# Expert 0's weights split during the attention, and the turning and gating moved into the dense block

### What is the reference?

```python
def _attn_ref(r, k, v, w, u):
    for t in range(S):
        kt, vt, rt, wt = (k[:, :, t], v[:, :, t], r[:, :, t], w[:, :, t])
        cur = np.einsum('bhd,bhe->bhde', u[None] * kt, vt)
        y[:, :, t] = np.einsum('bhd,bhde->bhe', rt, state + cur)
        state = wt[:, :, :, None] * state + np.einsum('bhd,bhe->bhde', kt, vt)

def _moe_ref(x, w_gate, w1, w2):        # N, D, E, F = 1536, 384, 8, 1024
    logits = x @ w_gate
    logits = logits - logits.max()
    P = np.exp(logits)
    for _ in range(8):
        P /= P.sum(1, keepdims=True) + 1e-09
        P /= P.sum(0, keepdims=True) + 1e-09
        P *= N / E
    for e in range(E):
        h = np.maximum(x @ w1[e], 0.0)
        ye = h @ w2[e]
        out += P[:, e:e + 1] * ye

x = _attn_ref(**attn)                   # turned to tokens x channels
x = _moe_ref(x, w_gate, w1, w2)
y = _moe2_ref(x, expert_emb, tau, w1, w2)   # top-1 routing by cosine similarity
```

### What was edited?

The high pieces of expert 0's weights are made by ScalarE at the end of pairs 2 to 6 of the attention, the low ones by GpSimd in pairs 3 to 7 (13 pieces) and by VectorE in the last pair (3 pieces). `to_channels` is gone: turning and gating stand in the dense block's expert 0, between the first three `hidden` steps, with banks of `acc` and `hid` as targets. The gate's high and low parts stand side by side in one operand of 16 columns, so that 6 matmuls take the place of 9 for each 512 tokens, and a product with two stacked identities adds the halves while it turns the logits back to tokens. The Sinkhorn iteration starts two steps later; so the first group's four tiles are copied without their factor, and ScalarE multiplies them with it in steps 12 to 15. The zeroing of the result is dropped, and the loads of expert 1's weights are issued from the start of the dense block, as soon as expert 0's are split.

```diff
@@ -61,6 +61,9 @@
         def sem(name):
             return ctx.enter_context(nc.semaphore(name))
 
+        PIECES = split_pieces(WPC)
+        NP = len(PIECES)
+        turns = {j: PIECES[3 * (j - 2):3 * (j - 1) if j < 6 else None] for j in range(2, 7)}
         two = range(2)
...
+            def low_pieces(pieces):
+                for c, m, a, b in pieces:
+                    pool.wait_ge(s_whi0, c + 1)
+                    pool.tensor_tensor(lo[m][:, a:b], raw[m][:, a:b], hi[m][:, a:b].bitcast(F32), ALU.subtract).then_inc(s_wlo0, 1)
+
...
                 pool.tensor_tensor(blocks(k_tile), blocks(k_blk[q]), coef(coef_k, 1), ALU.mult).then_inc(s_ktile, 1)
+                if j >= 3:
+                    low_pieces(PIECES[2 * j - 6:2 * j - 5])
                 if j >= 2:
@@ -210,7 +220,10 @@
                 scaled(j)
                 if j + 1 < PAIRS:
                     receiver_keys(j + 1)
+                if j >= 3:
+                    low_pieces(PIECES[2 * j - 5:2 * j - 4])
                 current_values(j)
+            low_pieces(PIECES[2 * PAIRS - 6:NP - 3])
 
         @block.scalar
+            def high_pieces(j):
+                for c, m, a, b in turns.get(j, []):
+                    act.wait_ge(s_raw[m], 16)
+                    act.activation(hi[m][:, a:b], raw[m][:, a:b], ACT.Copy).then_inc(s_whi0, 1)
+
@@ -268,6 +286,7 @@
                 halves(j)
                 divided(j, 1)
                 diagonal(j)
+                high_pieces(j)
...
                     masked(i, 1)
+                if i == PAIRS - 1:
+                    low_pieces(PIECES[NP - 3:NP - 2])
                 if back:
                     outputs(i, 0)
+                if i == PAIRS - 1:
+                    low_pieces(PIECES[NP - 2:NP])
@@ -518,102 +546,7 @@
                   src[one].rearrange("o (k p) n -> p (o k) n", p=P)).then_inc(done, 16)
 
 
-def to_channels(nc, x_tok, w_gate, ident, x_hi, x_lo, logits, row_max, raw, hi, lo, s_raw):
-
...
         s_wlo = sem("d_wlo")
-        s_zero = sem("d_zero")
+        s_xturn, s_xhi, s_xlo = sem("x_turned"), sem("x_high"), sem("x_low")
+        s_gsplit, s_lrow, s_lcopy = sem("x_gate_split"), sem("x_line_done"), sem("x_line_copied")
+        s_log, s_rowmax, s_scaled = sem("x_logits"), sem("x_row_max"), sem("x_scaled")
+        gate_parts = ctx.enter_context(nc.sbuf_tensor("gate_parts", [P, KD, 2 * E], F32R))
+        both = ctx.enter_context(nc.sbuf_tensor("both", [2 * E, E], F32))
+        gate_rows = ctx.enter_context(nc.sbuf_tensor("gate_rows", [2 * E, N], F32))
...
         STEPS = 8
-        ROOT_AT, NORM_AT = SINK + 1, SINK + 3
+        LATE = 2
+        ROOT_AT, NORM_AT = SINK + 1 + LATE, SINK + 3 + LATE
+        SCALE_AT = SINK + LATE + 2
+        jobs = [(k, g) for g in range(NG) for k in range(KD)]
         e_row = ctx.enter_context(nc.sbuf_tensor("e_row", [E, DM], F32))
...
+        x_turn = acc + hid[1:3] + acc[0:3]
...
         def _(sp):
+            sp.wait_ge(s_wlo0, NP)
             load_expert(sp, w1, w2, 1, raw, s_raw)
-            pool.memset(out[:, :, 0:DM], 0.0).then_inc(s_zero, 1)
...
 
+            def channels():
+                for n, (k, g) in enumerate(jobs):
+                    act.wait_ge(s_xturn, n + 1)
+                    act.activation(x_hi[:, k, g * GRP:(g + 1) * GRP], x_turn[n][:, :], ACT.Copy).then_inc(s_xhi, 1)
+
+            def lines():
+                for g in range(NG):
+                    act.wait_ge(s_lrow, g + 1)
+                    act.activation(gate_rows[:, g * GRP:(g + 1) * GRP], acc[g][0:2 * E, :], ACT.Copy).then_inc(s_lcopy, 1)
+
             def expert(e, q, splits):
                 for st in range(FL):
                     n = e * FL + st
@@ -799,7 +751,14 @@
                     if not (isinstance(e, int) and n < HB):
                         act.wait_ge(s_used, n - HB + 1)
                     act.activation(h_hi[st % HB][:, :], hid[st % HB][:, :], ACT.Relu).then_inc(s_hhi, 1)
-                    if isinstance(e, int) and n == 0:
+                    if isinstance(e, int) and n == 1:
+                        lines()
+                    if isinstance(e, int) and SCALE_AT <= n < SCALE_AT + GT:
+                        act.wait_ge(s_step, STEPS * SINK)
+                        act.wait_ge(s_out, GT)
+                        act.activation(out[:, n - SCALE_AT, 0:DM], out[:, n - SCALE_AT, 0:DM], ACT.Copy,
+                                       scale=probs[:, n - SCALE_AT:n - SCALE_AT + 1]).then_inc(s_scaled, 1)
+                    if isinstance(e, int) and n == LATE:
                         act.wait_ge(s_neg, 1)
...
-            dve.tensor_scalar(neg_max[:, :], logits[:, max_at:max_at + 1], -1.0, None, ALU.mult).then_inc(s_neg, 1)
+            def channels():
+                dve.wait_ge(s_gate_in, 16)
+                dve.tensor_copy(gate_parts[:, :, 0:E], gate[:, :, :]).then_inc(s_gsplit, 1)
+                dve.tensor_tensor(both[:, :], ident[0:2 * E, 0:E], ident[0:2 * E, E:2 * E], ALU.add).then_inc(s_gsplit, 1)
+                dve.wait_ge(s_gsplit, 1)
+                dve.tensor_tensor(gate_parts[:, :, E:2 * E], gate[:, :, :], gate_parts[:, :, 0:E].bitcast(F32), ALU.subtract).then_inc(s_gsplit, 1)
+                for n, (k, g) in enumerate(jobs):
+                    dve.wait_ge(s_xhi, n + 1)
+                    dve.tensor_tensor(x_lo[:, k, g * GRP:(g + 1) * GRP], x_turn[n][:, :],
+                                      x_hi[:, k, g * GRP:(g + 1) * GRP].bitcast(F32), ALU.subtract).then_inc(s_xlo, 1)
+
+            def largest():
+                dve.wait_ge(s_turn, 1)
+                dve.tensor_reduce(line_max[:, :], logits[0:1, line_at:line_at + P], AX.X, ALU.max).then_inc(s_line, 1)
+                dve.wait_ge(s_bc, 1)
+                dve.tensor_scalar(neg_max[:, :], logits[:, max_at:max_at + 1], -1.0, None, ALU.mult).then_inc(s_neg, 1)
 
...
                                              ALU.max, ALU.subtract).then_inc(s_hlo, 1)
-                    if isinstance(e, int) and 1 <= st <= SINK:
-                        columns(st - 1)
-                    if isinstance(e, int) and st < SINK:
-                        rows_of(st)
+                    if isinstance(e, int) and st == LATE - 1:
+                        dve.wait_ge(s_log, 1)
+                        dve.tensor_reduce(row_max[:, :], logits[:, 0:TT * E], AX.X, ALU.max).then_inc(s_rowmax, 1)
+                    if isinstance(e, int) and st == LATE:
+                        largest()
+                    if isinstance(e, int) and 1 <= st - LATE <= SINK:
+                        columns(st - LATE - 1)
+                    if isinstance(e, int) and 0 <= st - LATE < SINK:
+                        rows_of(st - LATE)
...
                     if st % KF == 0 and st:
                         add(e, st // KF - 1)
                 add(e, NG - 1)
+                if isinstance(e, int):
+                    dve.wait_ge(s_scaled, GT)
...
+                    if isinstance(e, int) and e == 0:
+                        if g == 0:
+                            dve.tensor_copy(out[:, t, 0:DM], acc[j][:, 0:DM]).then_inc(s_out, 1)
+                        else:
+                            dve.tensor_scalar(out[:, t, 0:DM], acc[j][:, 0:DM], p, None, ALU.mult).then_inc(s_out, 1)
+                    else:
+                        dve.scalar_tensor_tensor(out[:, t, 0:DM], acc[j][:, 0:DM], p, out[:, t, 0:DM],
+                                                 ALU.mult, ALU.add).then_inc(s_out, 1)
 
             done = [0]
...
                     pe.wait_ge(s_wlo, e * NP)
-                if not (isinstance(e, int) and n < HB):
+                if isinstance(e, int) and n < HB:
+                    pe.wait_ge(s_xlo, (KD, 5, 6)[n])
+                else:
                     pe.wait_ge(s_hlo, n - HB + 1)
...
 
+            def turn_x(a, b):
+                for n in range(a, b):
+                    k, g = jobs[n]
+                    if n >= 6:
+                        pe.wait_ge(s_xlo, n - 5)
+                    for j in range(GT):
+                        mm = pe.transpose(x_turn[n][:, j * P:(j + 1) * P], out[:, g * GT + j, k * P:(k + 1) * P], ident[:, :])
+                    mm.then_inc(s_xturn, 1)
+
+            def gating():
+                pe.wait_ge(s_gsplit, 3)
+                for g in range(NG):
+                    pe.wait_ge(s_xlo, 7 + g)
+                    for k in range(KD):
+                        x = slice(g * GRP, (g + 1) * GRP)
+                        pe.matmul(acc[g][0:2 * E, :], gate_parts[:, k, :], x_hi[:, k, x], start=(k == 0), stop=False, skip_group_check=True)
+                        mm = pe.matmul(acc[g][0:E, :], gate_parts[:, k, 0:E], x_lo[:, k, x], start=False, stop=(k == KD - 1),
+                                       skip_group_check=True)
+                    mm.then_inc(s_lrow, 1)
+
+            def to_tokens():
+                for t in range(TT):
+                    if t % GT == 0:
```

(70 more changed lines are left out.)

### Where does the old version spend its time?

The page is one execution under the profiler, slowest core; times in us unless marked ns, Lnnn a source line. Parts: engine busy times, 40 slices in busy tenths (PEclk is TensorE's granted clock), DMA queues, the critical chain, the costliest instruction groups (busy, mean ns, idle before and its releaser), DMA issues. The chain is left out here.

```text
span 1154.1 us, 18312 instructions
## 1 busy us (share of the span) xinstructions
PE 1132.6 (98%) x6902; PEld 1014.3 (88%) x6902; DVE 483.7 (42%) x916; ACT 438.8 (38%) x918; POOL 235.0 (20%) x237
## 2 busy tenths in 40 slices
PE   8999999999999999999999999999999998999997
PEld 6887798999999989999998999999999887999996
DVE  6885552212222221222222122222212464999995
ACT  5675332122122212212221221222123484888884
POOL 5664421022012102201210220121022220111111
PEclk9999999999999999999999999999999999999999
DMA  8420703200500310050031005003000315999991
GB/s 306 138 91 3 263 20 122 71 1 1 192 1 1 126 68 1 1 192 1 1 129 65 1 1 193 1 1 110 1 1 1 137 50 200 380 367 362 360 348 58
DMA packets 61413, 125.86 MB, mean 109 GB/s; under 512 B 3081, under 2 KB 45742, under 8 KB 61344
## 3 DMA queue, kind: packets, MB, share of 16 engines
q1 hardware_dynamic: 59360, 120.11, 29.6%
q0 software_dynamic: 1984, 4.75, 1.1%
HBM read 100.83 MB, written 25.39 MB: 109 GB/s over the span
## 5 line engine op out<-in xcount | busy, mean ns | idle before, releaser
L938 DVE SCALAR_TENSOR_TENSOR h_lo<-hid,h_hi 128x512 fp32r<-128x512 f32 x168 | 116.2, 692 | 498.2 <-ACT h_hi L801 498.2
L801 ACT ACTIVATE h_hi<-hid 128x512 fp32r<-128x512 f32 x168 | 100.5, 598 | 545.0 <-PE hid L1096 545.0
L759 POOL TENSOR_TENSOR w_lo<-raw,w_hi 128x384 fp32r<-128x384 f32 x128 | 130.7, 1022 | 643.0 <-ACT w_hi L793 643.0
L1109 PE MATMUL acc<-w_hi,h_hi 128*128 128x384 f32 x736 | 249.7, 339 | 0.0
L1109 PE MATMUL acc<-w_hi,h_lo 128*128 128x384 f32 x736 | 249.4, 339 | 0.0
L1109 PE MATMUL acc<-w_lo,h_hi 128*128 128x384 f32 x736 | 248.7, 338 | 0.0
L1096 PE MATMUL hid<-x_hi,w_hi 128*128 128x512 f32 x576 | 227.3, 395 | 0.3 <-issue 0.3
L1096 PE MATMUL hid<-x_hi,w_lo 128*128 128x512 f32 x576 | 227.1, 394 | 0.0
L1096 PE MATMUL hid<-x_lo,w_hi 128*128 128x512 f32 x576 | 226.9, 394 | 0.0
L1109 PEld LDWEIGHTS acc<-w_lo,h_hi 128*128 128x128 f32 x736 | 138.1, 188 | 8.5
L1109 PEld LDWEIGHTS acc<-w_hi,h_hi 128*128 128x128 f32 x736 | 138.1, 188 | 7.7
(11 more groups left out here) (241 smaller groups left out, 1364.9 us busy)
## 6 DMA issues: line engine op xcount, KB each, us to landing
raw<-in_moe_w SPq DMA_DIRECT2D x54, 1536.0 KB, 8.6
rows<-filler SPq DMA_DIRECT2D x8, 2328.0 KB, 17.6
m_x<-rows SPq DMA_DIRECT2D x19, 194.0 KB, 4.5
w_pad<-in_w SPq DMA_DIRECT2D x8, 396.5 KB, 3.4
k_ch<-in_k SPq DMA_DIRECT2D x8, 384.0 KB, 3.2
r_ch<-in_r SPq DMA_DIRECT2D x8, 384.0 KB, 3.9
v_sb<-in_v SPq DMA_DIRECT2D x8, 288.0 KB, 4.5
out_y<-m_y,m_token POOLq DMA_INDIRECT x19, 6.4
```

The source lines that it names most:

```text
L759: pool.tensor_tensor(lo[q][m][:, a:b], raw[m][:, a:b], hi[q][m][:, a:b].bitcast(F32), ALU.subtract).then_inc(s_wlo, 1)
L801: act.activation(h_hi[st % HB][:, :], hid[st % HB][:, :], ACT.Relu).then_inc(s_hhi, 1)
L938: dve.scalar_tensor_tensor(h_lo[st % HB][:, :], hid[st % HB][:, :], 0.0, h_hi[st % HB][:, :].bitcast(F32), ALU.max, ALU.subtract).then_inc ...
L1109: mm = pe.matmul(acc[j][:, 0:DM], a[st % HB][:, j * P:(j + 1) * P], b[q][1][:, f * DM:(f + 1) * DM], start=(f == 0 and x == 0), stop=(f == ...
```

### How fast was the old version?

| what | value |
|---|---|
| median of 3 executions | 1155.69 us (1155.05 to 1156.6) |
| the profiled execution's own time | 1155.86 us |
| its span in the profile | 1154.1 us |
| TensorE (PE) busy | 1132.6 us, 98% of the span |
| VectorE (DVE) / ScalarE (ACT) / GpSimd (POOL) busy | 483.7 / 438.8 / 235.0 us |
| granted TensorE clock, mean | 0.997 of full speed |
| length of one pair of the attention (start to start) | 11.15 us |
| last matmul of the attention ends | 105.44 us |
| one high piece of expert 0's weights on ACT / low piece on POOL | 519 / 1027 ns, 16 and 11 of them |
| the twelve small transposes of the logits to tokens on PE | 118.84 to 120.00 us |
| a pass of Sinkhorn row sums on DVE (four operations) | 157.40 to 158.49 us |

### What was predicted before the run?

TensorE was taken to bound the kernel nearly everywhere. A gain of 5.8 us, less one wait of some 0.8 us, left net 5.0 us from 1155.7 us: forecast 1150.6 us, range 1148.6 to 1153.2.

### What happened to the run time?

New time over old: 0.9973, so close to no change.

The changed kernel took 1153.76 us (median of 13; 1151.72 to 1157.02), the kernel before 1155.91 us on the same chip (median of 13; 1154.68 to 1160.56). The ratio is 0.9973, with a 95% interval of 0.9963 to 0.9984: faster by about 3 us (the two medians alone are 2.2 us apart). The profiled executions have spans of 1154.1 us before and 1152.5 us after.

What follows compares the result with a forecast made beforehand.

Steps and rivals of the forecast that it cites:

- The stretch from the attention to the first outward step: TensorE between attention and first outward matmul: ends at 123.2 us against 129.0 before with third hidden step, gaining 5.8 us.
- the twelve small products at 1.1 us: Term of the sum to the first outward step: the twelve small matmuls on TensorE were put at 1.1 us.
- I expect the attention to stay at its length.: Attention: split pieces fit idle gaps, 2.50 us per pair on ScalarE, similar on GpSimd and VectorE, so no added length.
- TensorE should wait some 0.8 us once: Expert 0, step 8: a 1.1 us pass of row sums precedes VectorE's adds, so TensorE waits some 0.8 us once.
- Kept to the end because TensorE stays full.: From the first expert to the kernel's end: the net gain of 5.0 us is kept, as TensorE stays full.
- The rival: Split pieces fall on the attention's path, 16 high ones costing 8.3 us, giving 1159.0 us; slower by over 0.2%: 0.04.

### Why was the prediction right in direction and too good in size?

**The outcome.** The change made the kernel faster by about 3 us (ratio 0.9973, 0.9963 to 0.9984), where 5.0 us were forecast. On the 1155.7 us that the forecast started from, this ratio gives 1152.6 us, inside the stated range of 1148.6 to 1153.2; the measured median, 1153.76 us, lies just above it. (1155.7 less 5.0 is 1150.7; the forecast has 1150.6.)

The main cause that TensorE's path shows is that the splitting of expert 0's weights no longer holds up the way from the attention to the first expert. With that half of the change alone the kernel took 1153.10 us, against 1153.24 us with all of it and 1157.47 us for the kernel before in the same job. In the kernel before, five low pieces of VectorE stood ahead of the maximum that ends the turning block (timeline of VectorE):

```profile
118.28 3.30 DVE L611 TENSOR_TENSOR w_lo<-raw,w_hi 128x384 fp32r<-128x384 f32 x5 [1.89 <-ACT w_hi L586]
121.50 0.25 DVE L613 TENSOR_REDUCE row_max<-logits 128x1 f32<-128x96 f32 x1
```

TensorE waited 2.07 us for this block's end; with the split moved alone it waited 0.61 us, and the way from its first transpose to the first outward matmul took 18.14 us in place of 20.60. The other half, the merge of turning and gating into the dense block with the stacked gate, saved 2.3 us more (17.93 us with a third hidden step of 2.1 us in them), but gave it all back: 1.4 us to the half clock behind the small matmuls that turn the logits back to tokens, 0.8 us to one wait for VectorE and some 0.9 us at the jumps of the expert loop. The small matmuls are its largest cost: with transposes there instead, and all else as in the change, the kernel took 1149.60 us.

**What the path does not explain.** In its two profiles the changed kernel is only 0.06 and 0.73 us ahead of the kernel before in the last expert, but its spans are 1.6 and 2.5 us shorter. The rest is one fall of the clock, which only the kernel before had, at 952 us; the same 22 filler matmuls, before and then after:

```profile
953.13 6.68 PE L1224 MATMUL hid<-filler,ident 128*128 128x256 f32 x22
```

```profile
952.73 5.00 PE L1251 MATMUL hid<-filler,ident 128*128 128x256 f32 x22
```

The other executions point the same way: the mean granted clock of the kernel before was 0.9957 over 26 executions, that of the changed kernel 0.9971 over 13 and 0.9975 over six more. As an estimate, 0.0014 to 0.0018 of 1155 us are 1.6 to 2.1 us. So a good part of the measured 3 us is less time at the half clock, of which the forecast held nothing, and that the total came within 2 us of it is partly luck. Whether that comes with the change is not shown. Nor is the clock all of it: in one job, at a mean clock of 0.997, six executions of the kernel before had a median of 1156.2 us and four of the changed kernel one of 1153.3 us. Single executions differ by 5 us and more with the mean clock: before, a span of 1152.6 us went with 1.0 and 1159.2 us with 0.993; after, 1149.9 us with 0.999 and 1155.3 us with 0.995.

**The stretch from the attention to the first outward step, added up to 123.2 us, a gain of 5.8.** This is the sum that failed, in one term: the twelve small products at 1.1 us. In the old kernel they were transposes, one record each. In the new one they are fp32 products with two stacked identities, which appear as 24 records and take 2.8 to 2.9 us. That is 1.7 us more than the term. The Trainium skill ("FP8 and Floating Point Precision", section "TensorE Precision Notes") says that true fp32 takes 4 passes through the array. This trace has two records per product, and the type fp32r brought the stretch from 2.88 to 1.43 us, so it agrees in kind (more than one pass) and shows a factor of two for these small products.

**The clock was not in the sum at all.** In all four profiles with the 24 small matmuls, of three kernels, the granted clock fell to 1.2 GHz right behind them (0.79, 0.50, 0.85 of full speed in three stretches of 2 us in the first of them), and the first outward step took 3.65 us in place of 2.25: 1.4 us. The fall came also when they were spread in three groups of 1.05 us within a hidden step, and when a hidden and an outward step stood between gating and them. It did not come in the profiles with 12 transposes (0.83 us) or 12 one-pass matmuls (1.43 us). So it goes with the 24 small matmuls, not with small plain matmuls as such and not with the gating ahead of them. The Trainium skill ("TensorE: Matmul & The Clock Gate", section "What's actually happening") says that the clock gate takes only the full and the half rate. The rows agree: matmuls stand 0.18 or 0.32 us apart. The loads of expert 1's weights run beside this stretch with and without the fall (DMA share 1.06). Why 24 bring the fall and 12 do not stays open: their number, the length of the stretch and the kind of product changed together. And one execution of the kernel with the small ones a step later had a mean clock of 1.0, so the fall is frequent and not certain.

**Together** these two are 3.1 us. In the profile of the changed kernel that has no fall in the attention, VectorE starts on step 18 of expert 0 1.81 us sooner than before, against the 5.0 predicted; 1.81 + 1.7 + 1.4 = 4.9. With the one-pass products, measured directly, it is 4.88 us. That both come so near to 5.0 is partly luck: the 0.37 us by which the attention grew (below) are in neither sum and must be made up by smaller terms.

**"I expect the attention to stay at its length."** Nearly. The pieces fit on ScalarE (0.4 to 1.1 us of the 2.50 us gap are left) and on GpSimd, but VectorE lost time that no idle row showed. Groups of VectorE in the last four pairs (57 to 103 us), before and then after (shapes, count, busy us, mean ns):

```profile
L334 DVE TENSOR_TENSOR kr_blk<-r_ch,pre 128x768 f32<-128x768 f32 x4 | 3.8, 948 | 0.0
...
L313 DVE TENSOR_SCALAR tot<-pre 128x24 f32<-128x24 f32 x3 | 1.5, 515 | 0.0
```

```profile
L353 DVE TENSOR_TENSOR kr_blk<-r_ch,pre 128x768 f32<-128x768 f32 x4 | 5.2, 1312 | 0.0
...
L332 DVE TENSOR_SCALAR tot<-pre 128x24 f32<-128x24 f32 x3 | 2.7, 887 | 0.0
```

The same two operations take 1.31 in place of 0.95 us and 0.89 in place of 0.52. The timelines of GpSimd and of VectorE after show when:

```profile
77.14 1.15 POOL L193 TENSOR_TENSOR cur_v<-v_sb,cur 128x576 f32<-128x576 f32 x1
...
81.51 1.01 POOL L179 TENSOR_TENSOR w_lo<-raw,w_hi 128x384 fp32r<-128x384 f32 x1
```

```profile
77.44 0.89 DVE L332 TENSOR_SCALAR tot<-pre 128x24 f32<-128x24 f32 x1
...
81.92 1.42 DVE L353 TENSOR_TENSOR kr_blk<-r_ch,pre 128x768 f32<-128x768 f32 x1
```

VectorE's scaling starts at 77.44, while GpSimd, pushed back by a piece, still makes `cur_v`, and ends at 78.33, just after that does (78.29). This is no single case. In all eight profiles together the scaling started 56 times while an instruction of GpSimd was running, and each time it ended 0.03 to 0.04 us after that one; eight times GpSimd was idle, and it took 0.15 to 0.17 us. So the 0.52 us of the kernel before were such a hold too, and the piece made it longer. The product of `r` (81.92) starts under GpSimd's piece (81.51 to 82.52) and takes 1.42 us. The Trainium skill ("GPSIMD Engine Reference", section "1. Specifications") says that GpSimd shares its SBUF interfaces with VectorE, in contention with instructions of two SBUF inputs or in a 2-port mode. The product of `r` has two SBUF inputs, and the masking, with one input in PSUM, kept its 0.55 us, so the rows agree; whether the scaling ran in such a mode they do not show. Where GpSimd's instruction began second, in the first pair (12.37 and 12.53 us), the product kept its 0.95 us. VectorE's slack took most of the loss: the attention grew by 0.37 us in all (pairs of 11.15 us became 11.3 in the last ones). The fall of the clock at 12 us, which three of the eight profiles have, added another 0.8 us in the first profile of the changed kernel.

**"TensorE should wait some 0.8 us once", in step 8.** Right: 0.79 us.

**"Kept to the end because TensorE stays full."** Not quite. Between step 18 of expert 0 and the last expert the changed kernel lost 0.9 us (from 0.99 to 0.06 us sooner than before, in its first profile) and 1.1 us in its second, at the jumps back of the expert loop, where TensorE idled for want of an instruction; the timeline of the kernel after at one of them:

```profile
631.70 0.49 PE L1083 MATMUL hid<-x_hi,w_hi 128*128 128x512 f32 x1 [0.63 <-issue]
```

The kernel before had 0.30 us at one jump and no idle row at this one. With the split alone nothing was lost there. I have not tried what sets it; it differs between kernels with the same loop and between executions of one kernel (0.63 and 0.41 us at this jump in the two profiles of the changed kernel).

**The rival,** pieces on the attention's path with 8.3 us and 1159.0 us in all, did not come: ScalarE's `cur` still waited for TensorE in every pair.

### What carries over to other kernels?

Before a small transposing product is written as an fp32 matmul, look at what the transpose cost and count the passes: twelve products of 16 rows by 8 columns cost 2.9 us and the half clock behind them another 1.4 us, twelve transposes 0.83 us and nothing behind. When a gain is a few tenths of a per cent, lay the lead that the profiles show beside the difference of the medians, with the mean clock of the executions: here 0.1 and 0.7 us of lead stood beside 3 us of difference. When two changes are made together, ask for each wait which of them removes it; here the cheap half (the split moved into idle gaps) removed the largest wait alone. And a gap on GpSimd is not free if VectorE works in SBUF in the same moment.

### What did the runs show of the hardware that I had not expected?

- The granted clock fell to 1.2 GHz behind 24 tiny matmuls although TensorE counted as busy throughout, also when they were mixed in three groups with full matmuls (0.74, 0.50 in the stretches behind); 12 of them, one-pass or as transposes, left it at full speed.
- The same kernel has the fall at 12 us (0.64, 0.51) in one execution and not in the next (1.00, 1.00); it moved the attention's end by 0.8 us.
- A VectorE scaling of 24 elements in each partition took 0.15 to 0.17 us with GpSimd idle. Started while GpSimd was working, it ended 0.03 to 0.04 us after GpSimd's instruction, in 56 cases of 56: 0.52 us before, 0.89 us with a piece ahead of it, up to 1.42 us. This counts as busy, not as waiting.
- A VectorE product of two SBUF inputs went from 0.95 to 1.42 us when it began under GpSimd's instruction, and kept its 0.95 us when GpSimd's began second.
- The jump back of a loop on TensorE cost between no idle row and 0.63 us at the same place of the same code in the kernels before and after, and 0.63 and 0.41 us in two executions of the same kernel.
